# Late loads of a recurrence unit issued one behind the other, and x ahead of w, in a fused recurrence and MLP kernel

**Profile.** The page is one execution under the profiler, slowest core; times in us unless marked ns, Lnnn a source line. Parts: engine busy times, 40 slices in busy tenths (PEclk is TensorE's granted clock), DMA queues, the critical chain, the costliest instruction groups (busy, mean ns, idle before and its releaser), DMA issues.

```text
span 1138.1 us, 36430 instructions
## 1 busy us (share of the span) xinstructions
PE 1064.8 (94%) x16018; PEld 909.3 (80%) x16018; DVE 598.6 (53%) x1306; ACT 397.1 (35%) x782; POOL 144.5 (13%) x179
## 2 busy tenths in 40 slices
PE   2588989998999999999999999999999999999998
PEld 1577878887878778888888778888888888888887
DVE  7798786766675866677564223443223232323222
ACT  2241343344434534444343334542223222222222
POOL 6223130403031321213010000000000000000000
PEclk9976779998999999999999999999999999999999
DMA  5836353343334442534243024220200102020000
GB/s 181 239 98 147 77 132 80 89 116 88 93 80 107 107 106 55 140 87 101 57 115 79 8 91 134 89 88 1 61 1 24 37 1 60 1 61 1 24 1 24
DMA packets 133856, 87.62 MB, mean 77 GB/s; under 512 B 98274, under 2 KB 113634, under 8 KB 133700
## 3 DMA queue, kind: packets, MB, share of 16 engines
q1 hardware_dynamic: 126740, 62.85, 22.0%
q0 software_dynamic: 6960, 22.45, 6.4%
HBM read 66.39 MB, written 18.87 MB: 75 GB/s over the span
## 4 chain that ended last, share of the span: by engine, by line
PE 82%; DVE 8%; issue 4%; DMA 2%; ACT 2%; POOL 1%; SPq 1%; ACTq 0%; DVEq 0%; POOLq 0%
PE bank L803 15%; PE bank L854 12%; PE pair L854 12%; PE bank L818 4%; PE bank L874 4%; PE bank L872 4%; PE bank L873 4%; PE bank L819 3%; PE bank L820 3%; DVE prod L1247 3%; DVE t_unit L1251 2%; PE bank L779 2%; PE bank L770 2%; PE bank L626 2%; PE bank L756 2%
## 5 line engine op out<-in xcount | busy, mean ns | idle before, releaser
L1296 DVE TENSOR_TENSOR g_lo<-g_full,g_hi 128x512 fp32r<-128x512 f32 x168 | 125.2, 745 | 237.1 <-ACT g_hi L1059 236.9
L1059 ACT CAST g_hi<-g_full 128x512 fp32r<-128x512 f32 x168 | 104.4, 621 | 134.7 <-DVE g_full L1348 131.6
L803 PE MATMUL bank<-x_hi,w_up 128*128 128x512 f32 x480 | 136.3, 414 | 9.1 <-issue 9.1
L1052 ACT ACTIVATE g_full<-bank 128x512 f32<-128x512 f32 x96 | 57.5, 599 | 218.0 <-PE bank L803 210.9
L1247 DVE TENSOR_TENSOR prod<-t_unit,p_unit 128x126 f32<-128x126 f32 (+22 forms) x372 | 103.0, 277 | 22.8 <-ACT t_unit L992 5.4
L1251 DVE TENSOR_TENSOR t_unit<-t_unit,prod 128x126 f32<-128x126 f32 (+22 forms) x372 | 107.6, 289 | 12.8
L803 PEld LDWEIGHTS bank<-x_hi,w_up 128*128 128x128 f32 x480 | 86.2, 191 | 28.7 <-issue 9.9
L1348 DVE TENSOR_TENSOR g_full<-pair,h_sb 128x512 f32<-128x512 f32 x36 | 24.9, 691 | 112.8 <-PE pair L854 112.0
L803 PE MATMUL bank<-x_lo,w_up 128*128 128x512 f32 x288 | 83.3, 398 | 0.0
L818 PE MATMUL bank<-g_hi,w_dn 128*128 128x512 f32 x192 | 77.3, 402 | 0.5 <-DVE g_lo L1296 0.2
L819 PE MATMUL bank<-g_hi,w_dn 128*128 128x512 f32 x192 | 75.6, 394 | 0.0
(11 more groups left out here) (146 smaller groups left out, 2382.0 us busy)
## 6 DMA issues: line engine op xcount, KB each, us to landing
p_unit<-p_dram SPq DMA_DIRECT2D x48, 128.0 KB, 2.7
stage<-in_w_out POOLq DMA_DIRECT2D x7, 640.0 KB, 5.6
v_tok<-in_vT SPq DMA_DIRECT2D x12, 320.0 KB, 3.1
v_nu<-in_vN SPq DMA_DIRECT2D x24, 160.0 KB, 5.6
x<-y_sb SPq DMA_DIRECT2D x48, 80.0 KB
k_sb<-in_kF POOLq DMA_DIRECT2D x22, 160.0 KB, 3.4
v_sb<-in_vF SPq DMA_DIRECT2D x22, 160.0 KB
r_sb<-in_rF SPq DMA_DIRECT2D x22, 160.0 KB
```

The source lines that it names most:

```text
L803: last = nc.tensor.matmul(up_bank(m)[:], lhs, rhs, start=(e == 0), stop=(e == len(products) - 1))
L1059: nc.scalar.copy(g_hi[:, m % 2], g_full[:]).then_inc(g_hi_ready, 1)
L1296: nc.vector.tensor_tensor(g_lo[:, m % 2], g_full[:], g_hi[:, m % 2].bitcast(F32), ALU.subtract).then_inc(g_lo_ready, 1)
```

**Old kernel.**

| | before |
|---|---|
| median of 3 runs | 1138.64 us (1134.8 to 1140.08) |
| profiled execution, own time / span | 1139.95 us / 1138.1 us |
| TensorE matmul, busy | 1064.8 us (94%) |
| VectorE, busy | 598.6 us (53%) |
| ScalarE, busy | 397.1 us (35%) |
| GpSimd, busy | 144.5 us (13%) |
| TensorE busy in 100 to 125 us, granted clock | 19.63 us, 0.55 |
| TensorE busy in 550 to 600 us, granted clock | 49.44 us, 1.00 |

**Reference program.**

```python
for t in range(S):                                     # r k v w a b: [4, 8, 768, 40]
    y[:, :, t] = einsum('bhd,bhde->bhe', rt, state)
    Sa = einsum('bhde,bhe->bhd', state, at)
    state = state * wt[:, :, None, :] - einsum('bhd,bhe->bhde', Sa, bt)
    state = state + einsum('bhd,bhe->bhde', vt, kt)
x = y.transpose(0, 2, 1, 3).reshape(3072, 320)
h = x @ w_in                                           # 320 -> 2048
x = maximum(0.01 * h, h) @ w_out                       # 2048 -> 320
gate = 1 / (1 + exp(-(x @ w_gate)))                    # 320 -> 1536
out = (gate * (x @ w_val)) @ moe2_w_out                # 1536 -> 320
```

**Change tried.**

`v_nu` is asked for first. From the second unit on, SyncE then waits until it has landed, asks for v, waits until that has landed, and asks for r. In the main loop `load_x` now stands before `load_w(n + 7)`.

```diff
@@ load_late
+                for i in range(2):
+                    sp.dma_start(v_nu[half(i), :, i].rearrange("p c q t -> p c (q t)"),
+                                 vN[u, i].rearrange("p c q t -> p c (q t)")).then_inc(v_nu_loaded, 16)
+                if u > 0:
+
+                    sp.wait_ge(v_nu_loaded, 32 * (u + 1))
                 for rows in ([slice(0, P)] if u == 0 else [half(0, D), half(1, D)]):
                     sp.dma_start(v_sb[rows].rearrange("p c q t -> p (c q t)"),
                                  vF[u, rows].rearrange("p c q t -> p (c q t)")).then_inc(v_loaded, 16)
+                if u > 0:
+                    sp.wait_ge(v_loaded, 32 * u + 16)
+                for rows in ([slice(0, P)] if u == 0 else [half(0, D), half(1, D)]):
                     sp.dma_start(r_sb[rows].rearrange("p c q t -> p (c q t)"),
                                  rF[u, rows].rearrange("p c q t -> p (c q t)")).then_inc(r_loaded, 16)
-                for i in range(2):
-                    sp.dma_start(v_nu[half(i), :, i].rearrange("p c q t -> p c (q t)"),
-                                 vN[u, i].rearrange("p c q t -> p c (q t)")).then_inc(v_nu_loaded, 16)
@@ sync_program
                 store_y(sp, n + 1)
-                load_w(sp, n + 7)
                 if g % 2 == 1:
                     load_x(sp, g // 2)
+                load_w(sp, n + 7)
```

**Predicted.** TensorE was taken as the bound. About 2 us lost in unit 1 and perhaps 1 us later, against 0.5 us from x and up to 1 us from a and b, gave +2 us, 1140.5 us; range 1135 to 1149 us, 8 in 10.

**Outcome.** New time over old: 1.0079, so slower.

| | before | after |
|---|---|---|
| median of 9 runs each | 1134.8 us (1130.07 to 1148.16) | 1143.83 us (1138.79 to 1149.58) |
| ratio after to before, 95% interval | | 1.0079 (1.0046 to 1.0111) |
| profiled execution, own time / span | 1139.95 / 1138.1 us | 1139.87 / 1138.2 us |
| TensorE matmul, busy | 1064.8 us (94%) | 1057.5 us (93%) |

The changed kernel is slower by 0.79%, or 9 us. The median before is now that of nine runs; the first three gave 1138.64 us. The two profiled executions have the same span.

What follows compares the result with a forecast made beforehand.

Steps and rivals of the forecast that it cites:

- x ahead of w: Main loop, first block: the only wait for x, 3.3 us, may shorten by about 0.5 us.
- What bounds the kernel: Stretch where the change acts: TensorE bounds it, busy 94% of the span, with no waits on v, r or v by token.
- The landing of r: Late loads in a row: r lands an estimated 12.4 us after the first request, 14 to 15 us in unit 1.
- The deadline of r in unit 1: Unit 1: loads start at 104.2 us, r is read at 116.8 us, 12.6 us later; about 2 us are lost.
- Later units: Late loads of units after unit 1: perhaps 1 us lost in one or two of them.
- a and b: Loads of a and b: they land sooner beside fewer bytes, worth up to 1 us.
- the way to 1132 us: Units 1 and 2: a lands 2 us sooner each time, half clock around 100 to 125 us ends sooner; faster by over 0.5%: 0.14.
- slower by over 0.5%: Whole kernel's timed result: this class was given a chance of 0.30, against 0.56 for within 0.5%.

**Why the prediction was right in kind and too small.**

**Main cause.** Asking for r only after v by token and then v have landed puts three transfers end to end. In unit 1, where the matmuls of the MLP don't run yet, r landed some 14 us after the first of them was asked for, and TensorE stood 5.3 us for it in the trace (in that of before it never waited for r). With this part of the change alone (the serial loads) the kernel took 1.0073 times as long as before; with the same order of requests but no waits for landing, 0.9958. With these waits in all units but unit 1 it took 1.0004; with them in unit 1 alone, 1.0038 (1.0011 to 1.0065), where TensorE stood 6.6 us for r; with the wait before r taken away in all units, 0.9997, where it stood 2.7 us. No effect of asking for x ahead of w is seen: 1.0004 (0.9969 to 1.0040) alone.

**What bounds the kernel.** TensorE, said the prediction, with little to win. Right: in the traces TensorE's waits grew by some 7 us, of which those for r, 8.3 us, are new.

**The landing of r.** Estimated at 12.4 us after the first request in a usual unit and 14 to 15 us in unit 1. Measured: 11.7 us at most in unit 5, just in time, and 14.35 us in unit 1 (14.7 and 15.1 us in the traces of the serial loads alone and of the waits in unit 1 alone). Right. In unit 1 v took 5.7 us to land, against about 4 in unit 5; from 104 to 108 us the DMA engines moved 350 GB/s, with 1.28 MB of weights asked for at 101.85 us among it. In unit 5 before, with all late loads asked for at once, the DMA engines fell idle some 7.5 us after the first request (314.6 to about 322 us); in a row r was read after 11.7 us, so the two waits added about 4 us at most. The Trainium skill, page "DMA: Bandwidth & Descriptors", section "Anatomy of one DMA", gives a transfer on GpSimd's path a fixed cost of about 2.0 us beside its bytes. Paid at every link, that would be an estimate of 2.0 us for each wait added; the trace, of loads on SyncE's path, does not contradict it, with up to about 2 us for each.

**The deadline of r in unit 1.** This is the step that was mis-sized. The prediction took 12.6 us from first request to first read from the trace of before, and so about 2 us of loss. But TensorE was late itself there: it had waited 2.2 us for a and 2.7 us at a point for which the profile names nothing, and ran at the granted clock of 0.50, the 1.2 GHz level, from 104 to 124 us. In the kernel after it was ready for r 9.1 us after the first request. The need was 3.5 us sooner than read, and the wait 5.3 us instead of 2. In the traces of the other six kernels TensorE was ready 8.5 to 10.2 us after the first request, so 12.6 us was the outlier. The trace of before lies 5 us above the median of its kernel, but that by itself says nothing: the trace with the waits in unit 1 alone lies 6.7 us above its own, and there TensorE was ready after 8.5 us. The sign to look for was the reader's own waits just ahead of its reading r.

**What comes on top of the stall.** The prediction priced the wait one to one. The windows of TensorE show what else can count (window, us; busy and instructions; granted clock; DMA share; GB/s). After:

```profile
108.00:112.00 4.00, 0.62 (x32) 1.00 0.33 104
112.00:116.00 4.00, 2.12 (x65) 0.67 0.46 105
116.00:120.00 4.00, 4.00 (x66) 0.50 0.02 4
120.00:124.00 4.00, 4.00 (x108) 0.55 0.14 36
```

and with no waits in unit 1:

```profile
108.00:112.00 4.00, 3.74 (x104) 0.75 1.00 290
112.00:116.00 4.00, 3.37 (x122) 1.00 0.72 201
116.00:120.00 4.00, 2.97 (x118) 1.00 0.17 45
120.00:124.00 4.00, 4.00 (x168) 1.00 0.48 124
```

In the first TensorE stands, then the clock falls to the 1.2 GHz level; in the second the clock stays up. The counts of matmuls do not compare, since the windows hold different work. The same work does: from the first matmuls that read r in unit 1 to those of `x_f` and `kb_tok` a few steps on, after and with no waits in unit 1 (ns of one, first and last start):

```profile
L762 PE MATMUL bank<-r_sb,v_sb x32: 311/311/365, 113.9 to 115.6; 40*64 40x64 f32 x32
L785 PE MATMUL bank<-x_f,kb_tok x32: 314/314/327, 121.3 to 123.0; 128*40 128x64 f32 x32
...
L762 PE MATMUL bank<-r_sb,v_sb x32: 218/218/267, 112.1 to 113.0; 40*64 40x64 f32 x32
L785 PE MATMUL bank<-x_f,kb_tok x32: 219/219/250, 117.0 to 117.9; 128*40 128x64 f32 x32
```

That is 9.1 us at the low level and 5.8 us at full clock, 3.3 us apart. The kernels with the serial loads alone and with the waits in unit 1 alone show the same fall, during or behind their stalls of 5.3 and 6.6 us. But the trace of before, with no stall for r, ran this stretch at 0.50 as well and took 9.0 us for it, and so did that with one wait (9.1 us), which was not slower in its timed runs; so it is not shown that the stall causes the fall. The timed runs carry a granted clock of the whole span, too. Its median was 0.974 for the change and 0.9745 for the serial loads alone, against 0.978 for the kernel before in the runs beside the latter. A difference of some 0.004 of 1140 us is an estimated 4 us of work at full clock. With a stall of 5.3 us that would come near the 9 us, but that the loss is this sum is not shown: with the waits in unit 1 alone the median was 0.9765 against 0.977, the stall in the trace 6.6 us, and the loss 0.38%, some 4 us. So how much of the 9 us the clock makes stays open.

**Later units.** Predicted: perhaps 1 us in one or two. In the trace after there are four waits for r of 0.4 to 1.1 us, 3.0 us in all. That they cost is not shown: with the waits for landing from unit 2 on the ratio is 1.0004 (0.9974 to 1.0034). The two halves, 0.38% with the waits in unit 1 alone and 0.04% with those in the later units alone, add up to less than the 0.79% of the whole; each is uncertain by 0.3%, and beside the kernel with the new order and no waits (0.9958) both would be losses, of about 0.8% and 0.5%. Unit 1 seems to carry the larger part: its waits alone cost 0.38%, and the change without them is 0.75% quicker than with them. How the rest is shared stays open.

**The gains set against it.** The prediction expected 0.5 us from x ahead of w: ScalarE waited 3.20 us instead of 3.3, so nothing. The step that failed is that the request for w delays x. Before x is loaded, SyncE waits until the last y is stored, and before the change the request for w ran within that wait (SyncE's queue in the trace of before):

```profile
144.09 0.96 SPq L521 DMA_DIRECT2D x<-y_sb  x2
145.10 0.89 SPq L389 DMA_DIRECT2D w_raw<-in_wF  x2
149.24 1.29 SPq L527 DMA_DIRECT2D x_f<-x  x2
```

x followed the store by 5.2 us there, by 4.5 us in the trace after and by 3.2 us in that with the new order of the late loads alone, where w stood ahead of x as before. What did change is w: it was asked for 1.0 us after that store before, and 7.3 us after it now.

The prediction also allowed up to 1 us for a and b, beside fewer bytes. The request for v, r and v by token waits for b to land before the change as well, so b (6.25 us in unit 1 in the trace after) never had them beside it. The wait of 2.2 us for a in unit 1 is gone in the trace after; it is gone too with x ahead of w alone, where all late loads go out at once, so fewer bytes in flight don't explain it. From 138 to 165 us, around unit 2, the waits for a were 2.5 us before, 1.4 us after and 1.1 us with x ahead of w alone. What of this is a gain is not shown, and the way to 1132 us that the prediction gave, with a landing 2 us sooner in units 1 and 2, did not come about: the timed kernel was slower.

**The sum.** +2 us became +9 us, 1140.5 us against 1143.83 us. The range held it, with some luck: the base from which the sum started, the median of three runs, was itself 4 us above that of nine, and from 1134.8 us the same sum would have given 1136.8 us, 7 us too little. The class that was measured, slower by over 0.5%, had been given 0.30, and a change within 0.5% 0.56.

**What to carry to other kernels.**

Making transfers wait for one another is safe only where the last of them still lands before its reader: add the links, in the unit in which the reader comes soonest and the other queues are fullest, and not in the steady ones. If an order is wanted, change the order of the requests first, and add a landing wait only before a transfer with room to spare. Before reading a deadline off a trace, look whether the reader was late for reasons of its own, and read it off more than one execution.

**What the runs showed of the hardware.**

In the traces of all three kernels in which TensorE stood 5.3 to 6.6 us, its clock fell to the 1.2 GHz level during the stall or at its end and stayed there until 123 to 125 us, some 10 to 14 us, added up from windows of 1 to 4 us. A long stall was not needed for a fall: with x ahead of w alone, and no wait above 2 us from 104 to 128 us, the clock fell as well (0.66, 0.50 and 0.56 in the windows from 116 to 128 us), and the kernel with one wait stood at 0.50 from 100 to 128 us. The two kernels that asked for everything at once in unit 1, v by token first, ran from 112 to 128 us at the full clock.

The load of v took 5.7 us in unit 1, with 1.28 MB of weights asked for at about the same time, and about 4 us in unit 5.
